# Experts of a fused attention, MLP and mixture-of-experts kernel taken in the order of their counts, with three tiles of the first beside the last group's routing

**Trace summary.** How to read it: one execution, slowest core, us unless ns; L and a number is a source line. 1 busy time by engine, 2 the same in 40 slices (tenths; PEclk the granted TensorE clock), 3 DMA queues, 4 the chain that set the end, 5 groups by cost and what they waited for, 6 DMA issues and landing times.

```text
span 1228.8 us, 20896 instructions
## 1 busy us (share of the span) xinstructions
PE 1164.3 (95%) x6347; PEld 1048.1 (85%) x6348; DVE 479.9 (39%) x1037; ACT 472.4 (38%) x861; POOL 498.1 (41%) x498
## 2 busy tenths in 40 slices
PE   5999999899999999999998289999999999999995
PEld 4899999799999999999998278888888888888884
DVE  6666666464354544444474411111111111114510
ACT  4777777434434343433433022222222222222221
POOL 6556556460010100101278579279995000007322
PEclk9999999999999999999999599999999999999998
DMA  5665653300010000101134454157511111118854
GB/s 143 183 175 160 184 139 102 138 1 1 1 53 0 29 23 0 52 0 52 51 120 154 139 173 179 43 203 292 179 43 43 37 48 34 49 47 287 287 104 77
DMA packets 85871, 123.61 MB, mean 101 GB/s; under 512 B 33856, under 2 KB 33856, under 8 KB 85824
## 3 DMA queue, kind: packets, MB, share of 16 engines
q1 hardware_dynamic: 66064, 79.14, 20.7%
q0 software_dynamic: 7520, 21.58, 6.2%
q10 hardware_dynamic: 12240, 22.30, 5.6%
HBM read 88.21 MB, written 34.77 MB: 100 GB/s over the span
## 4 chain that ended last, share of the span: by engine, by line
PE 87%; DMA 5%; DVE 2%; issue 2%; ACT 1%; POOL 1%; ACTq 1%; SPq 0%; POOLq 0%; DVEq 0%
PE ps L1151 8%; PE ps L1294 6%; PE ps L1295 6%; PE ps L1296 5%; PE ps L1319 5%; PE ps L1320 5%; PE ps L1318 5%; PE ps L1212 5%; PE ps L1214 5%; PE ps L1213 5%; PE ps L1196 5%; PE ps L1198 5%; PE ps L1197 5%; DMA out<-y_back,late_tok 4%; PE ps L1116 3%; PE ps L1304 2%
## 5 line engine op out<-in xcount | busy, mean ns | idle before, releaser
L480 POOL TENSOR_TENSOR W<-raw,W 128x512 fp32r<-128x512 f32 x160 | 208.5, 1303 | 13.4
L1030 DVE TENSOR_TENSOR hT_lo<-ps,hT_hi 128x512 fp32r<-128x512 f32 x82 | 52.8, 687 | 290.0 <-ACT hT_hi L709 290.0
L499 POOL DMA_INDIRECT x_sorted<-x,rows_of x36 | 36.3, 1008 | 289.0 <-DVE rows_of L914 276.9
L478 POOL TENSOR_SCALAR W<-raw 128x512 fp32r<-128x512 f32 x160 | 101.5, 634 | 100.7 <-DMA raw<-w_all 99.3
L635 ACT ACTIVATE h_abs<-ps 128x384 f32<-128x384 f32 x96 | 47.3, 492 | 240.2 <-PE ps L1198 225.4
L1196 PE MATMUL ps<-x_hi,W 128*128 128x384 f32 x384 | 132.1, 344 | 5.7 <-DVE g_sb L850 4.3
L1294 PE MATMUL ps<-W,xs_hi 128*128 x328 | 133.0, 406 | 3.3 <-DVE xs_lo L1024 3.3
L1318 PE MATMUL ps<-W,hT_hi 128*128 x328 | 130.0, 396 | 2.1 <-DVE hT_lo L1030 2.1
L850 DVE SCALAR_TENSOR_TENSOR g_sb<-ps,h_abs 128x384 f32<-128x384 f32 x96 | 53.6, 558 | 197.6 <-ACT h_abs L639 196.1
L1319 PE MATMUL ps<-W,hT_hi 128*128 x328 | 129.9, 396 | 0.0
L1320 PE MATMUL ps<-W,hT_lo 128*128 x328 | 129.9, 396 | 0.0
(11 more groups left out here) (183 smaller groups left out, 2318.6 us busy)
## 6 DMA issues: line engine op xcount, KB each, us to landing
raw<-w_all SPq DMA_DIRECT2D x80, 512.0 KB, 6.7
xs<-x_sorted ACTq DMA_DIRECT2D x41, 256.0 KB, 2.7
y_packed<-y_sb ACTq DMA_DIRECT2D x40, 256.0 KB, 2.0
q_raw<-qT SPq DMA_DIRECT2D x64, 144.0 KB, 3.0
k_raw<-kT SPq DMA_DIRECT2D x64, 144.0 KB, 3.1
y_packed<-zeros SPq DMA_DIRECT2D x19, 256.0 KB, 3.4
out<-y_high SPq DMA_DIRECT2D x18, 256.0 KB, 5.8
v_sb<-v SPq DMA_DIRECT2D x32, 128.0 KB, 2.2
```

The source lines that it names most:

```text
L480: pool.tensor_tensor(W[:, buf, 1, at], raw[buf][c // 2][:, c % 2, :], hi.bitcast(FP32), ALU.subtract).then_inc(s_w, 1)
```

**Timings so far.**

| what | value |
|---|---|
| time, median of 3 (range) | 1229.73 us (1227.62 to 1231.66) |
| profiled execution: its own time, its span | 1230.57 us, 1228.8 us |
| TensorE busy (share of the span) | 1164.3 us (95%) |
| VectorE, ScalarE, GpSimd busy | 479.9, 472.4, 498.1 us |
| expert tiles | 41 |
| start of the transposes of h of two tiles that follow each other | 740.32 and 752.74 us, so 12.42 us a tile |
| last matmul line of the experts: last start | 1217.1 us |
| TensorE busy and granted clock, 670 to 700 us | 6.74 us of 30, 0.58 |
| TensorE busy and granted clock, 749 to 1000 us | 251.00 us of 251, 1.00 |
| longest wait of TensorE | 19.9 us, for `xs<-x_sorted` |

**Task.**

```python
x = attn(q, k, v)                       # 4 batches, 8 heads, 576 tokens, head size 64 -> 2304 x 512
h = x @ w_in                            # 512 x 2048
x = (maximum(h, 0) + log1p(exp(-abs(h)))) @ w_out
noisy_logits = x @ w_gate + log1p(exp(x @ w_noise)) * noise      # 2304 x 8
top2 = argpartition(-noisy_logits, 2, axis=1)[:, :2]
top2_w = softmax over the two chosen logits
for e in range(8):
    for k in range(2):
        mask = top2[:, k] == e
        out[mask] += top2_w[mask, k, None] * (maximum(x[mask] @ w1[e], 0) @ w2[e])   # 512 -> 1024 -> 512
```

**Patch.** The experts are computed in an order chosen on the chip. After four groups, the expert with the highest count so far (`pick`) becomes the first; such an expert has at least 384 rows, so its first three tiles are full. Its weights are the first to be loaded, its tile 0 is loaded and transposed in the last MLP group and its up-projections stand between the last downs, and the rest of its tiles 0 to 2 is interleaved by hand with the routing of the last group. The others are sorted by their final counts (`choose_order`): the third largest first, the two largest at the end. The second expert's weights are now loaded after tile 3's rows, and the gates of the late tiles are gathered before the third set is split. The late tiles are eight where they were ten, and the eighteen token tiles are combined in three late tiles where it was four. The last MLP group leaves the loop on every engine. Lines of the diff, cut to its core (in the parts of ScalarE and of TensorE's sequence only the new lines):

```diff
-LATE = 10
+LATE = 8
...
-COMBINE = (0, 4, 5, 5, 4, 0, 0, 0, 0, 0)
+COMBINE = (0, 6, 6, 6, 0, 0, 0, 0)
...
+            def first_chunk(n):
+                return sp.value_load(table[0:1, T_ORDER + n - 2:T_ORDER + n - 1], min_val=2 * CPW, max_val=(NE + 1) * CPW)
...
+            sp.wait_ge(s_pick, 2)
+            first = first_chunk(2)
             for u in range(CPW // 2):
                 sp.wait_ge(s_up, before_last + 2 * u + 2)
-                load_pair(2, u)
-                if u >= 1:
-                    sp.wait_ge(s_down, downs + 2 * u)
-                    load_pair(3, u - 1)
+                load_pair(2, u, first)
             sp.wait_ge(s_down, GROUPS * DOWNS)
-            load_pair(3, CPW // 2 - 1)
+            sp.wait_ge(s_pad_rows, 2)
             sp.wait_ge(s_table, 1)
-            for e in range(NE // 2):
+            for e in range(5):
                 pad(sp, e)
+            sp.wait_ge(s_table, 3)
+            second = first_chunk(3)
+            sp.wait_ge(s_xs, 4 * 16)
+            for u in range(CPW // 2):
+                load_pair(3, u, second)
             sp.wait_ge(s_scat, 16 * 2 * NTILE)
             sp.wait_ge(s_pad, 16 * NE)
             sp.wait_ge(s_table, 3)
@@ -395,16 +434,19 @@
             for i in range(LATE):
                 row = sp.value_load(table[0:1, ds(bulk + (T_ROW + i), 1)], min_val=0, max_val=NE * CAP)
                 sp.dma_start(late_tok[:, i, :], x_sorted[ds(row, P), DM:XW].bitcast(I32)).then_inc(s_late_tok, 16)
-            for u in range(CPW // 2):
-                load_pair(4, u)
             sp.wait_ge(s_gates, GROUPS)
             sp.dma_start(gate_of.rearrange("(t p e) one -> p t (e one)", p=P, e=NE), gate_tab[:, :, :]).then_inc(s_gate_tab, 16)
+            third = first_chunk(4)
...
                 split_chunk(2, c)
-                if c >= 4:
-                    split_chunk(3, c - 4)
                 if c == 9:
                     scatter(GROUPS - 2)
-            scatter(GROUPS - 1)
-            for c in range(CPW - 4, CPW):
+            scatter(LAST)
+            for c in range(CPW):
                 split_chunk(3, c)
-            for n in range(4, SETS):
-                for c in range(CPW):
-                    split_chunk(n, c)
+            pool.wait_ge(s_table, 4)
             pool.wait_ge(s_late_at, 1)
             pool.wait_ge(s_gate_tab, 16)
             for i in range(LATE):
                 pool.indirect_dma_start(late_gate[:, i:i + 1], None, gate_of[:, :],
                                         bass.IndirectOffsetOnAxis(ap=late_at[:, i:i + 1], axis=0)).then_inc(s_late_gate, 16)
+            for n in range(4, SETS):
+                for c in range(CPW):
+                    split_chunk(n, c)
...
+                    if g is LAST and f == 8:
+                        act.wait_ge(s_pick, 1)
+                        row = first_row(0)
+                        act.wait_ge(s_scat, (LAST - 1) * (2 * GT * 16))
+                        load_tile(0, row)
+                        second = first_row(1)
+                    if g is LAST and f == 13:
+                        split_xs(0)
+                    if g is LAST and f == FC - 1:
+                        act.wait_ge(s_scat, LAST * (2 * GT * 16))
+                        load_tile(1, second)
             group(0, False)
             act.wait_ge(s_xT_sb, HEADS)
+            with act.Fori(1, LAST) as g:
                 group(g, True)
+            group(LAST, True)
+            relu(0, 0)
+            take_x2T(LAST)
+            relu(0, 1)
+            split_xs(1)
+            load_tile(2, first_row(2))
+            noise_scale(LAST)
+            take_rows(LAST, 0)
+            split_h(0, 0)
+            take_rows(LAST, 1)
+            split_h(0, 1)
+            relu(1, 0)
+            take_rows(LAST, 2)
+            split_xs(2)
+            relu(1, 1)
+            gate_ratio(LAST)
+            act.wait_ge(s_pad_rows, 2)
             act.wait_ge(s_table, 1)
+            for e in range(5, NE):
                 pad(act, e)
+            act.wait_ge(s_table, 2)
+            row = row_of(3)
             act.wait_ge(s_scat, 16 * 2 * NTILE)
             act.wait_ge(s_pad, 16 * NE)
+            load_tile(3, row)
+            store_y(0)
+            act.wait_ge(s_table, 3)
             bulk = act.value_load(table[0:1, T_BULK:T_BULK + 1], min_val=MINT - LATE, max_val=YT - LATE)
+            split_h(1, 0)
+            split_h(1, 1)
+            relu(2, 0)
+            relu(2, 1)
+            split_xs(3)
+            load_tile(4)
+            store_y(1)
...
+            def pick():
+                step(dve.tensor_scalar(caps, iota_e[:, :], float(CAP), None, ALU.mult))
+                step(dve.tensor_tensor(count, carry[:, :], caps, ALU.subtract))
+                step(dve.max(top, count))
+                step(dve.max_index(r_ix[:, 0, :], top, count))
+                step(dve.tensor_copy(favorite, r_ix[:, 0, 0:1].to_broadcast([P, NE])))
+                step(dve.tensor_tensor(chosen, iota_e[:, :], favorite, ALU.is_equal))
+                step(dve.tensor_tensor(others, iota_e[:, :], favorite, ALU.not_equal))
+                step(dve.tensor_scalar(base, favorite, float(CAP), None, ALU.mult))
+                dve.tensor_scalar(table[:, T_FIRST:T_FIRST + 3], iota_e[0:1, 0:3], float(P), base[0:1, 0:1],
+                                  ALU.mult, ALU.add).then_inc(s_pick, 1)
+                dve.tensor_scalar(table[:, T_ORDER:T_ORDER + 1], favorite[0:1, 0:1], float(CPW), float(2 * CPW),
+                                  ALU.mult, ALU.add).then_inc(s_pick, 1)
+            def choose_order():
+                step(dve.scalar_tensor_tensor(out=key, in0=count, scalar=float(NE), in1=iota_e[:, :], op0=ALU.mult,
+                                              op1=ALU.add))
+                step(dve.tensor_tensor(key, key, others, ALU.mult))
+                step(dve.tensor_tensor(key, key, chosen, ALU.subtract))
+                step(dve.max(top, key))
+                step(dve.max_index(r_ix[:, 0, :], top, key))
+                for p, n, first in ((0, 1, NE - 1), (1, NE - 3, 2), (NE - 2, 1, 1), (NE - 1, 1, 0)):
+                    step(dve.tensor_copy(order[:, p:p + n], r_ix[:, 0, first:first + n]))
+                step(dve.tensor_tensor(hot[:, :, :], order[:, :, None].to_broadcast([P, NE, NE]),
+                                       iota_e[:, None, :].to_broadcast([P, NE, NE]), ALU.is_equal))
+                step(dve.tensor_tensor(t_b[:, :, :], hot[:, :, :], count[:, None, :].to_broadcast([P, NE, NE]), ALU.mult))
+                step(dve.tensor_reduce(count, t_b[:, :, :], X, ALU.add))
+                step(dve.tensor_scalar(table[:, T_ORDER + 1:T_ORDER + NE], order[0:1, 1:NE], float(CPW), float(2 * CPW),
+                                       ALU.mult, ALU.add))
...
+                    if g is LAST and f == 0:
+                        pick()
+                    if g is LAST and f == 7:
                         count_up()
-                    if not routes and f == 10:
+                    if g is LAST and f == 11:
                         bounds()
+                        mark_tokens(LAST)
+                    if g is LAST and f == 12:
+                        make_pad_rows()
+                    if g is LAST and f == 13:
+                        split_xs(0)
...
+            group(LAST, True)
+            split_xs(1)
+            choose(LAST)
+            place(LAST)
             dve.wait_ge(s_routed, GROUPS)
             dve.tensor_copy(table[:, T_PAD:T_PAD + NE], carry[0:1, :]).then_inc(s_table, 1)
-            step(dve.tensor_tensor(count, carry[:, :], shift, ALU.subtract))
-            step(dve.tensor_scalar(count, count, 1.0 / P, None, ALU.mult))
+            split_h(0, 0)
+            split_h(0, 1)
+            split_xs(2)
+            step(dve.tensor_tensor(count, carry[:, :], caps, ALU.subtract))
+            choose_order()
...
+                    if last and f == 13:
+                        transpose_xs(0)
+                if last:
+                    expert_up(0, 0, FIRST_SET)
                 down(g, FC - 2)
+                if last:
+                    expert_up(0, 1, FIRST_SET)
...
+            transpose_xs(1)
             for j in range(GT):
+                route(LAST, j)
+            expert_up(1, 0, FIRST_SET)
+            turn(LAST, 0)
+            transpose_h(0)
+            turn(LAST, 1)
+            ranks(LAST)
+            transpose_xs(2)
+            turn(LAST, 2)
+            expert_up(1, 1, FIRST_SET)
+            expert_down(0, FIRST_SET)
+            expert_up(2, 0, FIRST_SET)
+            transpose_h(1)
+            expert_up(2, 1, FIRST_SET)
+            transpose_xs(3)
+            expert_down(1, FIRST_SET)
...
-            with pe.Fori(0, bulk) as t:
+            with pe.Fori(2, bulk) as t:
```

(139 more changed lines are left out.)

137 lines of the change are left out of this document (87 added, 50 removed).

**Estimate beforehand.** TensorE was taken to bound the expert stage, with the last group's routing as its one large hole. TensorE ending 19 us earlier, less 5 us given back at the end, made 14 us: 1216 us, range 1204 to 1226.

**After the run.** The kernel now needs 2.4% less time.

The changed kernel took 1201.31 us (median of 4, 1198.86 to 1201.87), the kernel before 1230.16 us in the same measurement: a ratio of 0.9764, 95% interval 0.9742 to 0.9785, so 28.9 us less. The profiled execution after took 1198.86 us, with a span of 1197.1. These are lines of its page: the busy times, and TensorE and its clock in 40 slices.

The account below looks back on a forecast made before the run.

Parts of the forecast that it names:

- The hole: Routing of the last MLP group: of at most 34 us removable, about 15 stay, so TensorE ends 19 us earlier.
- Tile 3's rows: Behind the last group's routing: taken to arrive 32 us after the last down product, against 27.5 before.
- a wait of 8: TensorE before tile 3: about 25 us of work fills the time to its rows, leaving 8 us idle.
- The lower clock: TensorE around the last group's routing: slow clock still costs 1 us of the 15 that stay.
- copies and handovers: Around the last group's routing: 2 us for x2T copies, 3 to 5 in handovers and the last group.
- The pace of a tile: Expert stage on TensorE: 12.42 us a tile, with no change of pace forecast.
- the last group: Last MLP group: counted with handovers as a cost to TensorE, 3 to 5 us together.
- The end: Gathers and adds around the last matmul: with eight late tiles they start later, the last add 7 us after; 5 us back.
- VectorE's three larger combines: Late combines in the expert stage: VectorE, waiting for gathers, may delay a tile by 1 to 3 us.
- The fear of a stall: Expert stage: late second-expert weights and late combines stall TensorE over 20 us together, giving 1236 us; slower had chance 0.06.

**Why the prediction had the direction right and the size wrong.**

The measured outcome is 28.9 us less (1230.16 to 1201.31 us), and its main cause is that three expert tiles whose rows are known early run where TensorE waited for the last group's routing. With those tiles taken back and all else kept, the kernel took 1217.28 us: they are worth 16.0 us. That kernel was still 12 us faster than the kernel before, and most of this comes from two side effects that were not in the sum: a shorter tile (7.4 us) and a shorter last MLP group (4.4 us).

- **The hole.** The prediction said that of about 34 us lost around the last group's routing some 15 would stay, a gain of 19. That sum held. Between the last MLP product and the last expert matmul the profile shows 34.5 us beyond the tiles and 4.5 us of routing before, and 15.7 after, 18.8 us less. Between 670 and 700 us TensorE was busy for 27.0 us where it had been 6.7, at a granted clock of 0.91 for 0.58, and the wait for rows of 19.9 us became one of 2.8. The terms were off, and that they cancelled is luck. Tile 3's rows were taken to be there 32 us after the last down product and came after 28.7, with a wait of 8 where 2.8 was measured. The lower clock was put at 1 us and cost about 5: it was granted three times, for 3.4 us each, at half speed. The rest is 5 us, where 5 to 7 were allowed for copies and handovers. And TensorE waited 2.65 us for VectorE, which the prediction did not have. VectorE's steps for the table of output rows took 7.5 us where they had taken 3.0, as GpSimd now split the second expert's weights beside them; with the tiles ahead taken back the same instructions met an idle GpSimd and took 3.1. The tiles ahead do not make all of the 18.8 us either: with them taken back, 4.4 us of it stayed, and what in the change makes those was not tried. (That kernel lost 2.8 us in other stretches against the kernel before, as much as executions differ there, so these 4.4 us do not show in its 12.)
- **The pace of a tile, missing in the prediction.** It took 12.42 us a tile for both kernels. After the change a tile takes 12.24, and over 41 tiles that is 7.4 us. The cause is not the order of work but the place of tensors in SBUF. Every product of the experts' second step reads hT, the hidden values, and W, the weights. A longer table and shorter late-token tensors had moved both, and their distance became a multiple of 512 bytes. With 416 unused bytes ahead of hT, which make the distance such a multiple, the kernel before took 1221.1 us beside 1228.7, with tiles of 12.23 us; with 32 unused bytes the changed kernel went back to 12.41 us a tile and 1204.45 us. The prediction argued from instructions and waits alone, and a diff that allocates also moves everything allocated behind it.
- **The last MLP group, with the wrong sign.** The prediction put "the last group" among the things that would cost TensorE time. It gained 4.4 us. In the kernel before GpSimd split the weights of two experts there without a pause, and routing steps of VectorE that take 0.16 us took up to 1.23; one up step (a product with w_in) waited 3.04 us for them, and behind that idle time TensorE's clock was granted at 0.50 for 3.4 us, so the next came 1.7 us late. The change leaves one expert's weights in that group. With that part alone in the kernel before, the group took 71.2 us for 76.2 (that kernel was slower in all, as its first expert then waited for the second's weights). By the Trainium skill, SBUF — State Buffer, section "SBUF: two separate sides", VectorE operations in a two-port mode or with two SBUF inputs and GpSimd operations take a shared port pair in turn, each for the whole instruction, those with two inputs only against a GpSimd operation that reads SBUF. The traces agree: the long steps have two SBUF inputs and lasted about as long as what was left of a GpSimd split of 1.29 or 0.62 us, and a step with one input that began inside such a split, at 640.21 us, took 0.18 us.
- **The end, a term that was not there.** The prediction gave back 5 us at the end, as with eight late tiles gathers and adds start later. The gathers started 92 us before the last matmul, close to the 90 foreseen, but the first add came 37 us before it where 33 was said, and the last add 3.6 us after it where 7 was said and 4.0 had been before. The adds were taken at 5.7 us each and followed each other every 5.76; before it had been 6.2 on average, so 5.7 was no reading of that trace. From the last matmul to the end of the span it was 11.2 us and is 10.8. VectorE's three larger combines delayed one tile by 0.4 us, where 1 to 3 were allowed.
- **The fear of a stall.** The second expert's weights, loaded late, were named as the way to slower. TensorE never waited for them: by the reference's counts the first expert has 1609 rows, so 13 tiles. The profile names a split for one wait, of 0.2 us, but that is in the first expert's fourth tile, whose weights were split long before. What late weights did cost is VectorE's time beside their split, told above: 2.65 us of waiting and, with the lower clock behind it, about 4.4 us.
- **The order by counts and the eight late tiles.** Taken back together, with the tiles ahead kept, the kernel took 1198.23 us. Together they carry none of the gain here.

So the steps that failed are the tile's duration, held equal without a look at the tensors' places, the last group's sign, and the 5 us given back at the end; inside the hole, the wait, the clock and VectorE's part were mis-sized and made up for each other. In the two profiled executions 18.8 + 7.4 + 4.4 + 0.4 and 0.6 ahead of the last group are the 31.7 us between their spans, to within rounding.

**What to carry to other kernels.**

Where a stage needs the final counts of a routing, look for work whose rows are certain earlier: the busiest expert after two thirds of the tokens has its first tiles full here, and they fill the wait. When a change allocates or resizes tensors, compare the pace of untouched steady work first, count of instructions in one unbroken window, before any gain is put down to the new order. When weights are prepared on GpSimd, keep them out of stretches where VectorE runs a chain of short steps that TensorE waits for; this change took them out of one such stretch and put them into another.

**What the runs showed of the hardware that I had not expected.**

The pace of TensorE's products depended on where a tensor lies in SBUF, at a granted clock of 1.00 and with no wait in the profile. They took 0.227 us each where the distance of hT_hi and W is a multiple of 512 bytes, and 0.233 to 0.234 us where it is 32, 96 or 128 more, about 3% of a product's time. Whether the distance counts or hT's own place modulo 256 or 512, and by which mechanism, was not shown. The Trainium skill, SBUF — State Buffer, section "Who interferes with whom", has TensorE read its moving operand and its weights by two independent ports. No run here shows whether the 3% arise between these two reads or in one of them.

A wait of TensorE can cost more than its length. In the kernel before it stood idle for 3.04 us behind the late routing steps, and its clock was then at 0.50 for 3.4 us, which is another 1.7 us. After the change the same came with the waits of 2.83 and 2.65 us. It is no fixed price: with 32 bytes ahead of hT a wait of 2.74 us for the same rows had a clock of 1.00 around it.
